# Kernel with attention, MLP and token mixing: the token weights' sums and halves are formed beside attention, part by part

**Profiler page.** How to read it: one execution, slowest core, us unless ns; L and a number is a source line. 1 busy time by engine, 2 the same in 40 slices (tenths; PEclk the granted TensorE clock), 3 DMA queues, 4 the chain that set the end, 5 groups by cost and what they waited for, 6 DMA issues and landing times.

```text
span 520.4 us, 8774 instructions
## 1 busy us (share of the span) xinstructions
PE 511.6 (98%) x3326; PEld 466.5 (90%) x3326; DVE 282.9 (54%) x700; ACT 181.6 (35%) x455; POOL 260.7 (50%) x254
## 2 busy tenths in 40 slices
PE   8999999999999999999999999999999998999997
PEld 6788899889988998999889998888888998999997
DVE  7875757558557553322221322155555899995242
ACT  6654454354443521111101220265576323331010
POOL 5892733214404000799999889531345559920000
PEclk9999999999999999999999999999999999999999
DMA  8953044221320003047736625530022566637232
GB/s 242 306 205 89 1 159 159 63 79 41 93 69 0 23 0 122 8 155 274 272 123 240 249 96 213 212 122 1 1 60 64 147 185 164 194 99 216 64 117 91
DMA packets 27691, 65.27 MB, mean 125 GB/s; under 512 B 2816, under 2 KB 12032, under 8 KB 26112
## 3 DMA queue, kind: packets, MB, share of 16 engines
q1 hardware_dynamic: 27504, 64.70, 37.9%
q10 hardware_dynamic: 144, 0.00, 0.0%
HBM read 45.03 MB, written 19.66 MB: 124 GB/s over the span
## 4 chain that ended last, share of the span: by engine, by line
PE 86%; DVE 7%; ACT 3%; issue 2%; POOL 1%; DMA 0%; DVEq 0%; ACTq 0%
PE bank L1091 13%; PE bank L1071 13%; PE bank L1301 13%; PE bank L1319 12%; PE bank L1819 11%; PE bank L1854 6%; PE bank L1591 5%; PE bank L619 4%; PE bank L599 3%; PE bank L572 2%; PE bank L582 1%; DVE apart L1744 1%; DVE apart L1747 1%; PE bank L1001 1%; PE bank L538 1%
## 5 line engine op out<-in xcount | busy, mean ns | idle before, releaser
L1071 PE MATMUL bank<-xnT,w1h 128*128 128x256 f32 x384 | 73.3, 290 | 0.3 <-issue 0.3
L1301 PE MATMUL bank<-xnT,w1h 128*128 128x384 f32 x256 | 65.2, 335 | 0.0
L1071 PEld LDWEIGHTS bank<-xnT,w1h 128*128 128x128 f32 x384 | 59.7, 190 | 2.9 <-issue 1.2
L1071 PE MATMUL bank<-xnT,w1l 128*128 128x256 f32 x192 | 54.2, 282 | 0.0
L1819 PE MATMUL bank<-ring,z_hi 128*128 128x384 f32 x192 | 49.5, 338 | 0.1
L1282 ACT ACTIVATE hTh<-bank 128x384 fp32r<-128x384 f32 x32 | 15.5, 491 | 95.7 <-PE bank L1301 95.7
L522 ACT ACTIVATE sp_buf<-sp_buf,row_max 128x256 f32<-128x256 f32 (+1 forms) x96 | 46.0, 482 | 8.1 <-DVE row_max L463 8.1
L1301 PEld LDWEIGHTS bank<-xnT,w1h 128*128 128x128 f32 x256 | 46.4, 188 | 0.6
L1259 DVE SCALAR_TENSOR_TENSOR hTl<-bank,hTh 128x384 fp32r<-128x384 f32 x32 | 17.7, 557 | 50.7 <-ACT hTh L1282 50.7
L1301 PE MATMUL bank<-xnT,w1l 128*128 128x384 f32 x128 | 42.9, 335 | 0.0
L993 POOL TENSOR_TENSOR rstd<-rtmp,minus_half 128x2 f32<-128x2 f32 x6 | 4.4, 727 | 76.4 <-DVE rtmp L965 76.4
(11 more groups left out here) (173 smaller groups left out, 1285.1 us busy)
## 6 DMA issues: line engine op xcount, KB each, us to landing
ring<-tok_parts SPq DMA_DIRECT2D x42, 384.0 KB, 3.5
tok_parts<-tok_mixed SPq DMA_DIRECT2D x6, 1536.0 KB, 5.7
raw<-w SPq DMA_DIRECT2D x8, 1024.0 KB, 6.5
tok_parts<-tok_plain SPq DMA_DIRECT2D x6, 1152.0 KB, 5.2
tok_sb<-wtokT SPq DMA_DIRECT2D x6, 768.0 KB, 6.8
v_sb<-vwin SPq DMA_DIRECT2D x16, 256.0 KB, 2.9
k_sb<-kcols SPq DMA_DIRECT2D x16, 200.0 KB, 4.2
q_sb<-qT SPq DMA_DIRECT2D x24, 128.0 KB, 4.1
```

The source lines that it names most:

```text
L1071: last = nc.tensor.matmul(bank_of(n)[:, 0:AN], wt[q][:, d, f * P:(f + 1) * P], xnT[:, AT * c:AT * c + AT, low, d, :], start=(d, m) == orde ...
L1301: last = nc.tensor.matmul(h_bank[f % 2][:, 0:CN], wt[slot][:, d, fs], tokens(low, d), start=first, stop=(d == DC - 1 and wt is w1l))
```

**Starting point.**

| what | value |
|---|---|
| median of 3 executions | 522.11 us (521.73 to 523.09) |
| the profiled execution: its time | 522.16 us |
| the profiled execution: span of its trace | 520.4 us |
| TensorE (PE) busy with matmuls | 511.6 us, 98% of the span |
| GpSimd (POOL) busy | 260.7 us, 50% |
| VectorE (DVE) busy | 282.9 us, 54% |
| ScalarE (ACT) busy | 181.6 us, 35% |
| granted TensorE clock | 1.00 of full speed |

**Reference program.**

```python
a = softmax(scale * q @ k.T + bias, masked)          # per head
x = (a @ v).transpose(0, 2, 1, 3).reshape(B, S, H * D)
xn = (x - mu) / np.sqrt(var + 1e-06) * g_ln
x = x + np.maximum(xn @ w_ch1, 0.0) @ w_ch2
theta = x @ w_theta
zr, zi = x * np.cos(theta), x * np.sin(theta)
y = einsum('ts,bsd->btd', w_tok_r, zr) + einsum('ts,bsd->btd', w_tok_i, zi)
u = x + y
return u + np.maximum(u @ w_ch, 0.0)
```

**Modification.** The sums and halves of the token weights are formed in 42 units (six row tiles, seven parts each), of which 28 stand between the splits of q and k of the attention blocks, four after each odd block from 11 to 23, and 14 behind the last `norm_root` of the early stage. Their source quadrants and three output buffers lie in the raw buffers, which are free once quarters 0 and 1 are split. The loads of the third quarter's w1 and w2 (`load_raw` 4 and 5) stand behind the last store of a unit; before they stood at blocks 12 and 14. A sum now overwrites one of its two operands.

```diff
--- before.py
+++ after.py
@@ -54,9 +54,12 @@
 CN = CT * P
 HALVES = TILES // CT
 PARTS = 7
-PLAIN = 3
 MASKED = 8e9
 FAR = 2.0 ** 38
+OUTS = 3
+UNITS_BESIDE = 4
+STAGE_ORDER = (2, 3, 5, 0, 4, 1, 6)
+QUADRANTS = ((0, 0), (0, 1), (1, 0), (1, 1))
 WARM = (8, 2, 2, 1, 3)
 SCALE = DH ** -0.5
 LN_EPS = 1e-6
@@ -329,6 +332,69 @@
                                     ALU.subtract).then_inc(qk_low, 1)
             nc.gpsimd.tensor_tensor(k_lo[:, s, 0:width], keys, k_high.bitcast(F32), ALU.subtract).then_inc(qk_low, 1)
 
+        raw_at = region - 16 * KB
+
+        def in_raw(name, kb, shape, dt=F32):
+            return sb(name, shape, dt, at=raw_at + kb * KB)[0]
+
+        tok_sb = in_raw("tok_sb", 0, [P, 4, CN])
+        tok_out = [in_raw(f"tok_out{n}", 6 + 3 * n, [P, 2, CN], F32R) for n in range(OUTS)]
+        tok_loaded = [sem(f"tok_loaded{n}") for n in range(4)]
+        tok_stored = [sem(f"tok_stored{n}") for n in range(OUTS)]
+        tok_summed, tok_high, tok_split = sem("tok_summed"), sem("tok_high"), sem("tok_split")
+        STAGED = TILES * PARTS
+
+        def units_beside(k):
+
+            n = UNITS_BESIDE * ((k - SPLIT_FROM) // 2)
+            return range(n, n + UNITS_BESIDE * (k % 2))
+
+        def quadrant(s, n):
+
+            return tok_sb[:, n if n < 2 else 2 + (n - s) % 2, :]
+
+        def load_quadrant(sp, s, n):
+
+            if s == 0:
+                sp.wait_ge(w_split, 2 * EARLY_QUARTERS * DC)
+            else:
+                sp.wait_ge(tok_split, PARTS * (s - 1) + {3: 3, 2: 5, 0: 7, 1: 7}[n])
+            half, r = QUADRANTS[n]
+            sp.dma_start(quadrant(s, n), wtokT[r, s * P:(s + 1) * P, half * CN:(half + 1) * CN]).then_inc(
+                tok_loaded[n], 16)
+
+        def store_unit(sp, n):
+
+            s, m = divmod(n, PARTS)
+            sp.wait_ge(tok_split, n + 1)
+            sp.dma_start(tok_parts[s, :, STAGE_ORDER[m], :, :], tok_out[n % OUTS][:, :, :].bitcast(F32)).then_inc(
+                tok_stored[n % OUTS], 16)
+            if s + 1 < TILES:
+                for quad in {2: (3,), 4: (2,), 6: (0, 1)}.get(m, ()):
+                    load_quadrant(sp, s + 1, quad)
+
+        def stage_unit(pool, n):
+
+            s, m = divmod(n, PARTS)
+            a11, a12, a21, a22 = (quadrant(s, quad) for quad in range(4))
+            source, total = ((a22, None), (a22, (a21, a22, ALU.add)), (a21, (a11, a21, ALU.subtract)),
+                             (a11, None), (a11, (a22, a11, ALU.subtract)),
+                             (a12, None), (a12, (a12, a11, ALU.subtract)))[m]
+            for quad in {0: (3,), 1: (2,), 2: (0,), 5: (1,)}.get(m, ()):
+                pool.wait_ge(tok_loaded[quad], 16 * (s + 1))
+            if total:
+                if n > 0:
+                    pool.wait_ge(tok_split, n)
+                nc.gpsimd.tensor_tensor(source, total[0], total[1], total[2]).then_inc(tok_summed, 1)
+                pool.wait_ge(tok_summed, 4 * s + {1: 1, 2: 2, 4: 3, 6: 4}[m])
+            if n >= OUTS:
+                pool.wait_ge(tok_stored[n % OUTS], 16 * (n // OUTS))
+            out = tok_out[n % OUTS]
+            nc.gpsimd.tensor_scalar(out[:, 0, :], source, 1.0, 0.0, ALU.mult, ALU.add).then_inc(tok_high, 1)
+            pool.wait_ge(tok_high, n + 1)
+            nc.gpsimd.tensor_tensor(out[:, 1, :], source, out[:, 0, :].bitcast(F32), ALU.subtract).then_inc(
+                tok_split, 1)
+
         def wide(eng):
 
             eng.wait_ge(over_ready, 1)
@@ -366,13 +432,25 @@
             load_v(3)
             load_raw(sp, 1)
             load_v(4)
-            raws = {7: 2, 8: 3, 12: 4, 14: 5}
+            raws = {7: 2, 8: 3}
             for k in range(6, BLOCKS + 1):
                 if k < BLOCKS:
                     load_qk(k)
                 load_v(k - 1)
                 if k in raws:
                     load_raw(sp, raws[k])
+                if k == SPLIT_FROM + 1:
+                    for n in (3, 2, 0, 1):
+                        load_quadrant(sp, 0, n)
+                elif k >= SPLIT_FROM + 2:
+                    for n in units_beside(k - 1):
+                        store_unit(sp, n)
+            for n in range(units_beside(BLOCKS).start, STAGED):
+                store_unit(sp, n)
+            for n in range(OUTS):
+                sp.wait_ge(tok_stored[n], 16 * (STAGED // OUTS))
+            load_raw(sp, 4)
+            load_raw(sp, 5)
 
         def tables_pool(pool):
             nc.gpsimd.iota(iota_rel[:, 0:P], [[-1, P]], base=P - G_CAP, channel_multiplier=1,
@@ -826,42 +904,13 @@
             if free_at[n]:
                 pe.wait_ge(turn_out, free_at[n])
 
-        tok_sb = placed("tok_sb", 124, [P, 2, 2, SEQ])
-        tok_sum = placed("tok_sum", 136, [P, PARTS - PLAIN, CN])
-        tok_plain = placed("tok_plain", 142, [P, PLAIN, 2, CN], F32R)
-        tok_mixed = placed("tok_mixed", 151, [P, PARTS - PLAIN, 2, CN], F32R)
-        tok_loaded = [sem(f"tok_loaded{s}") for s in range(2)]
-        tok_step, plain_ready, mixed_ready = sem("tok_step"), sem("plain_ready"), sem("mixed_ready")
-        plain_stored, mixed_stored = sem("plain_stored"), sem("mixed_stored")
-
         def mlp_sync(sp):
-            def load_tok(s):
-                if s >= 2:
-                    sp.wait_ge(plain_ready, s - 1)
-                sp.dma_start(tok_sb[:, s % 2, :, :], wtokT[:, s * P:(s + 1) * P, :].rearrange(
-                    "r p n -> p r n")).then_inc(tok_loaded[s % 2], 16)
-
-            def store_tok(s):
-                sp.wait_ge(plain_ready, s + 1)
-                sp.dma_start(tok_parts[s, :, 0:PLAIN, :, :], tok_plain[:, :, :, :].bitcast(F32)).then_inc(plain_stored, 16)
-                if s + 2 < TILES:
-                    load_tok(s + 2)
-                sp.wait_ge(mixed_ready, s + 1)
-                sp.dma_start(tok_parts[s, :, PLAIN:PARTS, :, :], tok_mixed[:, :, :, :].bitcast(F32)).then_inc(mixed_stored, 16)
-
-            sp.wait_ge(turn_mm, turn["xT", EARLY - 1, DC - 1] + 1)
-            load_tok(0)
-            load_tok(1)
             for j in range(6, 2 * QUARTERS):
                 load_raw(sp, j)
-            store_tok(0)
-            store_tok(1)
             sp.wait_ge(w_split, (2 * QUARTERS - 1) * DC)
             sp.dma_start(raw_theta, w_theta.rearrange("(c p) n -> p c n", p=P)).then_inc(theta_loaded, 16)
             sp.wait_ge(w_split, 2 * QUARTERS * DC)
             sp.dma_start(raw_ch, w_ch.rearrange("(c p) n -> p c n", p=P)).then_inc(ch_loaded, 16)
-            for s in range(2, TILES):
-                store_tok(s)
 
         def early_pool(pool):
             pool.wait_ge(dist_ready, 1)
@@ -882,47 +931,18 @@
             split_raw(pool, 3, (2, 3))
             for k in range(SPLIT_FROM, BLOCKS):
                 split_qk(pool, k)
+                for n in units_beside(k):
+                    stage_unit(pool, n)
                 if k >= 3 * PAIRS and k % PAIRS == 1:
                     norm_root(pool, k // PAIRS - 1)
             norm_root(pool, EARLY - 1)
+            for n in range(units_beside(BLOCKS).start, STAGED):
+                stage_unit(pool, n)
 
         def mlp_pool(pool):
-
-            steps = [0]
-
-            def step(ins):
-
-                steps[0] += 1
-                ins.then_inc(tok_step, 1)
-                pool.wait_ge(tok_step, steps[0])
-
-            def high(out, src):
-                return nc.gpsimd.tensor_scalar(out, src, 1.0, 0.0, ALU.mult, ALU.add)
 
             def low(out, src, hi):
                 return nc.gpsimd.tensor_tensor(out, src, hi.bitcast(F32), ALU.subtract)
-
-            def stage_tok(s):
-                pool.wait_ge(tok_loaded[s % 2], 16 * (s // 2 + 1))
-                if s >= 1:
-                    pool.wait_ge(mixed_ready, s)
-                w = tok_sb[:, s % 2, :, :]
-                first, last = w[:, :, 0:CN], w[:, 1, CN:SEQ]
-                a11, a12, a21, a22 = w[:, 0, 0:CN], w[:, 1, 0:CN], w[:, 0, CN:SEQ], w[:, 1, CN:SEQ]
-                nc.gpsimd.tensor_tensor(tok_sum[:, 2, :], a11, a21, ALU.subtract)
-                step(nc.gpsimd.tensor_tensor(tok_sum[:, 0, :], a21, a22, ALU.add))
-                step(nc.gpsimd.tensor_tensor(tok_sum[:, 1, :], tok_sum[:, 0, :], a11, ALU.subtract))
-                step(nc.gpsimd.tensor_tensor(tok_sum[:, 3, :], a12, tok_sum[:, 1, :], ALU.subtract))
-                if s >= 1:
-                    pool.wait_ge(plain_stored, 16 * s)
-                high(tok_plain[:, 0:2, 0, :], first)
-                step(high(tok_plain[:, 2, 0, :], last))
-                low(tok_plain[:, 0:2, 1, :], first, tok_plain[:, 0:2, 0, :])
-                low(tok_plain[:, 2, 1, :], last, tok_plain[:, 2, 0, :]).then_inc(plain_ready, 1)
-                if s >= 1:
-                    pool.wait_ge(mixed_stored, 16 * s)
-                step(high(tok_mixed[:, :, 0, :], tok_sum[:, :, :]))
-                low(tok_mixed[:, :, 1, :], tok_sum[:, :, :], tok_mixed[:, :, 0, :]).then_inc(mixed_ready, 1)
 
             def split_quarter(quarter):
```

(17 more changed lines are left out.)

**Outcome.** The edit cost 3.8% of the run time.

The kernel after takes 542.56 us (541.10 to 543.29, six executions) against 522.26 us of the kernel before on the same chips: 20.3 us more, a ratio of 1.038 with a 95% interval of 1.0365 to 1.0395. The profiled execution took 541.39 us with a span of 539.6 us, against 522.16 and 520.4 us before, so the two traces hold 19.2 us of the difference.

The account below looks back on a forecast made before the run. TensorE was taken to bound the kernel. To 522.1 us came 18 us, from 17 us of idle TensorE ahead of the late MLP and 1 us of stalls beside attention: 540 us, range 535 to 545.

Parts of the forecast that it names:

- TensorE bounds the kernel, and taking staging off GpSimd in the late MLP frees nothing: Whole kernel: TensorE busy for 98% of the span; removing 82 us of GpSimd staging from the late MLP saves nothing.
- The chain from the last root to w1: Before the late MLP: 14 units from 190.0 us, last store, w1 load, then split, ending at 239.4 us.
- 17 us of idle TensorE ahead of the late MLP: Between early stage and late MLP: TensorE stands idle for 17 us until the third quarter's w1 is split.
- Stalls beside attention, 1 us (at most 1 to 2): Early stage, 28 units beside attention: late splits and roots stall TensorE at most 1 or 2 us; 1 us counted.
- The slow clock, "could add a little": Behind TensorE's pause ahead of the late MLP: slow clock could add a little; no size given.
- The other side, 521 us, with w1 ready by 222 us: Root to late MLP: more slack, w1 ready by 222 us, calmer evictions, 521 us; faster 0.02, within 0.3% 0.04.

**Why the prediction was right.**

The prediction was 540 us, range 535 to 545; measured were 542.56 us.

**The main cause.** The kernel is slower because the weights of the MLP's third quarter can be loaded and split only behind the last 14 of the 42 units of token weights, and those stand behind the last root of the early stage. TensorE waits 14.7 us ahead of the late MLP and then runs 4.6 us at half clock, which costs another 2.2 us. With these 14 units in other buffers and moved into the late MLP, and the 28 others still beside attention, the kernel took 525.3 us, 17.3 us less. With other buffers alone it took 534.2 us: 8.4 us of the loss are the reload of the shared raw buffers (store 2.3 us, load 5.3 us), and another 8.9 us are GpSimd's order, with the 14 units ahead of the split (6.7 us of wait were left there, and the slow clock behind it cost 1.8 us).

**TensorE bounds the kernel, and taking staging off GpSimd in the late MLP frees nothing.** This held. The prediction put this staging at 82 us; its instructions in the trace before add up to 79 us, and nothing in the sum used the number. Before, TensorE was busy for 98% of the span, and its matmuls of the late MLP and of the mixing cost the same after: the mixing's 192 matmuls with z_hi took 49.5 us before and 49.4 us after. No wait behind the late MLP became shorter; the only one over 1 us, 1.4 us for an addition by VectorE in the mixing, is there in both.

**The chain from the last root to w1.** This is the step that carried the forecast, link by link:

| link | predicted | measured |
|---|---|---|
| last root ended, first unit starts | 190.0 us | 191.3 us |
| 14 units | 31.5 us | 32.3 us |
| last store lands | 3.5 us, taken from a load of the same size | 2.3 us, and 0.15 us to the next issue |
| load of w1 | 6.5 us | 5.3 us, and 0.15 us to the split |
| split of w1 | 7.9 us | 7.8 us |
| w1 ready, late MLP starts | 239.4 us | 239.35 us |

The two transfers came 2.4 us sooner than the medians on which the forecast was based (why isn't shown); a root 1.3 us later and 0.8 us in the units took most of that back. That the end fits to 0.1 us is in part luck: it fits better than its parts do.

**17 us of idle TensorE ahead of the late MLP.** Measured were 14.7 us. The prediction counted from the early stage's old end, 222.3 us, but the early stage itself ended 2.2 us later, so this part of the loss fell into the early stage. The late MLP's start moved by 17.06 us all the same.

**Stalls beside attention, 1 us (at most 1 to 2).** Too small for the early stage: its last matmul started 2.2 us later, and counted from a common attention block (44.14 us before, 43.74 after) 2.6 us later. TensorE's visible new waits there are three of 0.5 us, 1.5 us together; where the rest went isn't shown. The part ahead of the last root moved the root by 1.4 us and with it the whole chain; the rest fell into the wait and cost nothing. With this term the forecast had the late MLP start at 240.4 us; it started 1 us sooner, since the transfers were shorter.

**The slow clock, "could add a little".** This is the term that was mis-sized: it was left out of the sum and measured 2.2 us, the largest part of the 2.6 us by which the forecast was low. Until the wait the granted clock was 1.00 (2.4 GHz), from 227 us to the end of the wait, with TensorE idle, it was 0.50, the lower level of 1.2 GHz, and it came back at about 244.0 us, with TensorE busy since 239.35 us. In that time a single 128x384 matmul took 0.52 us in place of 0.34. With 64 matmuls that nothing reads in the wait the clock stayed at 1.00 and the first four groups of the late MLP (48 matmuls) took 8.45 us in place of 10.56. The Trainium skill, TensorE: Matmul & The Clock Gate, section "What's actually happening", says that the throttled state is the default and that work releases it, at 1.2 or 2.4 GHz; the trace agrees, with 0.50 and 1.00 and nothing held between.

**The other side, 521 us, with w1 ready by 222 us.** It didn't come about. The stores did overlap the units (only the last one stood in the chain), but that saves nothing where GpSimd's instructions set the rate: with six of the 14 units put into the time in which GpSimd waited for the root, the wait fell by 13.2 us, the full price of six units, to 1.5 us, and the kernel took 527.3 us.

**What stays open.** Even with the 14 units in the late MLP the kernel is 0.6% slower than before (525.3 against 522.4 us). The spans of the two traces differ by 2.6 us. Of these, 1.2 us stand ahead of the first of the units, behind a wait of 1.6 us for a load of k at 16.7 us, which the trace of the kernel after doesn't have; whether the unprofiled executions have it isn't known. Behind that the early stage is 1.6 us longer than before, counted from a common attention block, and its two stalls stand ahead of transposes of xn behind the fourth and the fifth of the six roots. In the kernel after the same two stalls are there, and these roots were late behind units: the fourth by about 1.5 us (121.04 us in place of 119.92 before, while TensorE was 0.4 us ahead of it), and the fifth came at 157.50 us in place of 155.40. Late roots and slower VectorE operations, told below, are both possible causes; no run parts the two, and a kernel with fewer units in a batch wasn't tried.

**What to carry to other kernels.**

When idle buffers are lent to other work, write down who needs them next and run the chain backwards from that need: last use, store landing, reload, processing, first consumer. Here 28 units beside attention cost about 3 us at most, and the 14 that didn't fit cost 17. An engine with gaps isn't free at a given place in its order: GpSimd sat idle for 14.7 us just ahead of the root and had 32 us of work just behind it; moving part of the work across that one instruction gave back 15.2 us. And a wait of TensorE should be priced with the time at low clock behind it, here 2.2 us on 14.7 us.

**What the runs showed of the hardware that was not expected.**

VectorE becomes slower beside GpSimd, even in small operations. The lines show a 128x2 operation that reads two tiles and VectorE's two operations of 128x512 that write xn, together, behind the last root: in the kernel before with GpSimd idle, in the kernel after with units beside them, and in the kernel with the 14 units in the late MLP, idle again. The pair took 1.82 us in the kernel after and 0.88 and 0.87 us in the others; the 128x2 operation took 0.88 us there and 0.16 us in both others.

```profile
190.40 0.16 DVE L977 SCALAR_TENSOR_TENSOR rstd<-rtmp,rstd 128x2 f32<-128x2 f32 x1
...
190.81 0.88 DVE L986 TENSOR_SCALAR xn<-x,mean_var 128x512 f32<-128x512 f32 x2
```

```profile
192.09 0.88 DVE L991 SCALAR_TENSOR_TENSOR rstd<-rtmp,rstd 128x2 f32<-128x2 f32 x1
...
193.23 1.82 DVE L1000 TENSOR_SCALAR xn<-x,mean_var 128x512 f32<-128x512 f32 x2
```

GpSimd beside the small one, in the kernel after:

```profile
191.94 1.02 POOL L395 TENSOR_TENSOR tok_out<-tok_sb,tok_out 128x384 fp32r<-128x384 f32 x1
```

The kernel with the 14 units in the late MLP:

```profile
193.24 0.16 DVE L1007 SCALAR_TENSOR_TENSOR rstd<-rtmp,rstd 128x2 f32<-128x2 f32 x1
...
193.65 0.87 DVE L1016 TENSOR_SCALAR xn<-x,mean_var 128x512 f32<-128x512 f32 x2
```

0.94 us more for the pair and 0.72 us for the small one are each less than one operation of GpSimd (1.02 us), so each is within what a wait for one to end would cost. The small one even ends with GpSimd's: at 192.97 us, where GpSimd's operation ran from 191.94 to 192.96 us. The Trainium skill, SBUF — State Buffer, section "Who interferes with whom", gives a mechanism: the two engines share a pair of ports under an exclusive lock, taken by VectorE in its two-port modes and where it reads two tiles beside a GpSimd operation that reads, and the one that comes second stands still. The times in the three traces agree with it; they don't show the ports themselves. In the kernel after, a stall of TensorE of 0.47 us follows at 195.52 us, on a conversion of VectorE behind xn; that root was not late (it waited for VectorE), and with GpSimd idle there the stall is gone. A late root is ruled out there; the slower VectorE operations are the likely cause, and no run tests them alone. So staging beside attention costs something even where GpSimd is in time for its own deadlines.

Also, the clock fell in a wait of 6.7 us (other buffers for the 14 units, their order kept: 0.51 from 232.1 to 236.0 us) and not in one of 1.5 us (1.00 around it, with six units ahead of the root).
